# FFN2's linear term moved from a VectorE pass to a ScalarE line and an adding DMA

## What was changed

FFN2's term a1 * h of the numerator was multiplied and added by VectorE, reading PSUM (numerator_end). Now ScalarE writes it into a new tile `ramp`, as a fourth pass over the PSUM tile, and a DMA on GpSimd's queue adds `ramp` into `num`. The PSUM tile is freed by the ScalarE pass (s_ramp). `ramp` is one buffer: the next pass waits for the DMA before (s_joined), and so does VectorE's divide. It acts in all steps but the last of block 14 and those of block 15, which had such a sum by DMA already.

```diff
@@ semaphores and tiles @@
+        ramp = sb("ramp", [P, 2 * NT])
...
-        s_num = sem("s_num")
+        s_ramp = sem("s_ramp")
+        s_joined = sem("s_joined")
@@ GpSimd @@
+            def add_ramp(b, i):
+                n = b * STEPS + i
+                pool.wait_ge(s_m1, n + 1)
+                pool.wait_ge(s_ramp, n + 1)
+                pool.dma_start(num[:, i % 4, :], ramp[:, :], accum_op=ALU.add).then_inc(s_joined, 16)
+
+            for n in range((NB - 1) * STEPS - 1):
+                add_ramp(n // STEPS, n % STEPS)
             add_product(NB - 2, STEPS - 1)
@@ TensorE, in2 (and the like in out2) @@
                 elif borrows_y2(b, i) or borrows_y2(b, i - 1):
-                    when(pe, s_num, b * STEPS + i - 1)
+                    when(pe, s_ramp, b * STEPS + i - 1)
                 else:
-                    when(pe, s_num, b * STEPS + i)
+                    when(pe, s_ramp, b * STEPS + i)
@@ ScalarE @@
+            def ramped(b, i):
+
+                n = b * STEPS + i
+                when(act, s_joined, n * 16)
+                nc.scalar.activation(ramp[:, :], flat(hidden2(b, i)), ACT.Copy, scale=aneg[:, 1:2])\
+                    .then_inc(s_ramp, 1)
...
                         square(b - 1, i - 1)
                         slope(b - 1, i - 1)
                         scaled_abs(b - 1, i - 1)
+                        ramped(b - 1, i - 1)
                     if i == 0 and have(b - 2):
                         square(b - 2, STEPS - 1)
                         slope(b - 2, STEPS - 1)
                         scaled_abs(b - 2, STEPS - 1)
+                        ramped(b - 2, STEPS - 1)
@@ VectorE @@
-            def numerator_end(b, i):
-
-                n = b * STEPS + i
-                u = num[:, i % 4, :]
-                dve.wait_ge(s_m1, n + 1)
-                dve.wait_ge(s_abs, n + 1)
-                nc.vector.scalar_tensor_tensor(u, flat(hidden2(b, i)), aneg[:, 1:2], u, ALU.mult, ALU.add)\
-                    .then_inc(s_num, 1)
...
+                dve.wait_ge(s_joined, 16 * (b * STEPS + i + 1))
                 nc.vector.scalar_tensor_tensor(gate2(b, i), num[:, i % 4, :], aneg[:, 0:1], den[:, i % 4, :],
                                                ALU.add, ALU.mult).then_inc(s_g2, 1)
...
                         numerator_start(b - 1, i - 1)
-                        if i % 2 == 1:
-                            denominator(b - 1, i - 1)
-                        numerator_end(b - 1, i - 1)
-                        if i % 2 == 0:
-                            denominator(b - 1, i - 1)
+                        denominator(b - 1, i - 1)
...
                         numerator_start(b - 2, STEPS - 1)
-                        numerator_end(b - 2, STEPS - 1)
```

More of the change, by code:

```diff
@@ L494, in out2 @@
                 if i == 0 and (only1(b) or late(b)):
-                    pe.wait_ge(s_num, LAG - 1 if only1(b) else b * STEPS + STEPS - 1)
+                    pe.wait_ge(s_ramp, LAG - 1 if only1(b) else b * STEPS + STEPS - 1)
                 out_proj(1, result(b)[0], gate2(b, i), i, s_out2_late if late(b) else s_out2)
```

## The program it belongs to

```python
def _moe_ref(x, w_in, w_out):
    h = x @ w_in
    g = h * (1.0 / (1.0 + np.exp(-h)))
    return (g @ w_out).astype(np.float32)

def _moe2_ref(x, w_in, w_out, a, b):
    h = x @ w_in
    h2 = h * h
    h3 = h2 * h
    P = a[0] + a[1] * h + a[2] * h2 + a[3] * h3
    Q = 1.0 + np.abs(b[0]) * np.abs(h) + np.abs(b[1]) * h2
    g = P / (Q + 1e-06)
    return (g @ w_out).astype(np.float32)
```

## The kernel as it stood

| | before |
|---|---|
| measured time, median of 3 runs | 1315.17 us (1313.95 to 1315.81) |
| profiled execution, its own time | 1316.16 us |
| its span | 1314.4 us |
| TensorE (PE) busy | 1293.6 us, 98% |
| VectorE (DVE) busy | 1180.0 us, 90% |
| ScalarE (ACT) busy | 1018.7 us, 78% |
| GpSimd (POOL) busy | 10.8 us, 1% |
| granted TensorE clock, mean | 0.999 |

### One profiled run, no edit

How to read it: one execution, slowest core, us unless ns; L and a number is a source line. 1 busy time by engine, 2 the same in 40 slices (tenths; PEclk the granted TensorE clock), 3 DMA queues, 4 the chain that set the end, 5 groups by cost and what they waited for, 6 DMA issues and landing times.

```text
span 1314.4 us, 18275 instructions
## 1 busy us (share of the span) xinstructions
PE 1293.6 (98%) x6942; PEld 1178.7 (90%) x6942; DVE 1180.0 (90%) x1136; ACT 1018.7 (78%) x1027; POOL 10.8 (1%) x18
## 2 busy tenths in 40 slices
PE   8989999999999999999999999999999999999988
PEld 7878999999999999999999999999999999999878
DVE  7996998989989899898989989899898998987997
ACT  3586887877877877977878877777878779778896
POOL 0000000000000000000000000000000000000011
PEclk9999999999999999999999999999999999999999
DMA  9200000000000000000000000000000000000044
GB/s 277 76 31 0 1 13 30 12 30 0 12 30 12 30 0 16 26 12 30 12 30 0 12 30 12 30 0 12 30 12 30 0 32 10 12 0 13 1 80 88
DMA packets 12672, 35.60 MB, mean 27 GB/s; under 512 B 1390, under 2 KB 5998, under 8 KB 12268
## 3 DMA queue, kind: packets, MB, share of 16 engines
q1 hardware_dynamic: 11356, 30.60, 7.0%
q0 software_dynamic: 1296, 4.72, 1.9%
HBM read 24.31 MB, written 6.29 MB: 23 GB/s over the span
## 4 chain that ended last, share of the span: by engine, by line
PE 91%; ACT 5%; DVE 2%; issue 1%; DMA 0%; SPq 0%; ACTq 0%; DVEq 0%
PE y L404 47%; PE h L395 41%; ACT inv L638 1%; ACT num L616 1%; ACT den L630 1%; ACT sq L606 0%; PE h L368 0%; PE y L368 0%; ACT wout L623 0%; DMA late_g<-in_x_dram 0%; ACT g L598 0%; DVE late_g L838 0%; PE y L395 0%; PE y L423 0%; PE y L428 0%
## 5 line engine op out<-in xcount | busy, mean ns | idle before, releaser
L404 PE MATMUL y<-wout,g 128*128 128x192 f32 x2048 | 353.5, 326 | 0.0
L404 PEld LDWEIGHTS y<-wout,g 128*128 128x128 f32 x2048 | 338.1, 190 | 8.8
L404 PE MATMUL y<-wout,num 128*128 128x192 f32 x1904 | 328.9, 326 | 0.0
L404 PEld LDWEIGHTS y<-wout,num 128*128 128x128 f32 x1904 | 313.0, 190 | 0.5
L598 ACT ACTIVATE g<-h 128x1024 f32<-128x1024 f32 x128 | 131.5, 1027 | 171.0 <-PE h L395 160.3
L779 DVE TENSOR_TENSOR num<-num,sq 128x1024 f32<-128x1024 f32 x128 | 156.5, 1223 | 68.1 <-ACT num L616 68.0
L395 PE MATMUL h<-x_a_hi,win_a_hi 128*128 128x512 f32 x504 | 175.6, 430 | 14.7 <-ACT g L598 5.9
L803 DVE SCALAR_TENSOR_TENSOR den<-den,inv 128x1024 f32<-128x1024 f32 x127 | 150.0, 1219 | 31.3 <-ACT inv L643 31.3
L606 ACT ACTIVATE sq<-h 128x1024 f32<-128x1024 f32 x124 | 126.6, 1021 | 60.9 <-PE h L395 60.5
L796 DVE SCALAR_TENSOR_TENSOR den<-sq,babs,den 128x1024 f32<-128x1024 f32 x128 | 163.6, 1278 | 3.7 <-ACT den L630 3.3
L395 PE MATMUL h<-x_a_hi,win_a_lo 128*128 128x512 f32 x504 | 156.7, 392 | 0.0
(11 more groups left out here) (105 smaller groups left out, 1111.1 us busy)
## 6 DMA issues: line engine op xcount, KB each, us to landing
late_g<-in_x_dram SPq DMA_DIRECT2D x14, 960.0 KB, 4.7
out_dram<-y2s SPq DMA_DIRECT2D x15, 384.0 KB, 2.3
wout<-num POOLq DMA_DIRECT2D x7, 512.0 KB, 4.5
late_g<-in_weight_gen_dram SPq DMA_DIRECT2D x1, 1568.0 KB, 11.7
wout<-in_moe_w_out_dram SPq DMA_DIRECT2D x4, 384.0 KB, 8.0
wout<-in_moe_w_out_dram SPq DMA_DIRECT2D x1, 1536.0 KB, 21.7
num<-in_moe_w_in_dram SPq DMA_DIRECT2D x4, 256.0 KB, 6.9
num<-in_moe_w_in_dram SPq DMA_DIRECT2D x8, 128.0 KB, 7.1
```

The lines of the kernel that those rows point to most:

```text
L404: last = nc.tensor.matmul(y[:, j // 2, (j % 2) * D:(j % 2 + 1) * D], g[:, q * NT + j * P:q * NT + (j + 1) * P], wout[n][:, f, :], start=(f ...
```

## Measured

The edit cost 2.3% of the run time.

The kernel takes 1345.74 us (median of 4 runs, 1345.09 to 1346.51) against 1315.04 us before, measured beside it: a ratio of 1.0233, 95% interval [1.0218, 1.0248]. It is slower by 30.7 us. The profiled execution took 1345.09 us, its span is 1343.3 us (before: 1316.16 and 1314.4 us, so 28.9 us between the spans).

A forecast was written before the change was run, and what follows sets the result against it. TensorE was taken to bound the steady blocks, with ScalarE's chain deciding at block turns. Some 1.95 us of new wait per block over 13 blocks is 25 us: 1315.2 + 25 = 1340 us, range 1329 to 1348 us.

The forecast's parts named there:

- What bounds the kernel: Steady blocks: TensorE bounds, busy except one 0.27 us wait per block; VectorE has room, ScalarE too on average.
- SiLU as the thing waited for: Block turn: FFN1's step 1 matmul needs SiLU's end; rival says otherwise, 1312 us; faster by over 0.2% has chance 0.06.
- the one chain: Block turn, ScalarE from split of x1 at 605.20 to SiLU's end at 620.72, with a single gap of 0.23 us.
- The price per turn: Block turn: two ramps add 2.22 us; less gap 0.23 and margin 0.05, some 1.95 us new TensorE wait.
- a margin: Block turn: TensorE's first matmul of FFN1's step 1 starts 0.05 us after SiLU ends, taken off the added time.
- 13 turns: The added wait counted over 13 blocks, 25 us in all.
- a few us for other places: Small extra stalls in step 4, or a gain in the first blocks, would move the forecast by a few us.
- The step 4: Step 4, where ScalarE also drains y2: small extra stalls could move the time by a few us.
- The adding DMA: Each step: lands in about 4.5 us inside a step of about 10 us, so the single ramp buffer frees in time.
- The wait that was removed: TensorE's 0.27 us per block for VectorE's last read of FFN2's PSUM tile: removal gives nothing, lying before the ScalarE chain.

## Review

### Why the prediction was right, and what it sized wrongly

**The main cause.** The kernel lost 30.7 us, most of it because the added passes lengthen the chain that TensorE waits for at the turn of a block. In its step 7 and the next block's step 0, ScalarE ran one chain without slack: split of x1, three passes over FFN2's tile, two estimates, three passes again, SiLU, with two table loads. TensorE's next in-projection, which needs the tile that SiLU reads, started 0.05 us after it. The change puts a fourth pass into each of the two sets. The chain grew from 15.57 to 17.20 us, a block from 79.58 to 81.25 us, and 14 turns of 1.67 us make 23.4 of the 28.9 us between the spans. With VectorE's pass put back in steps 6 and 7 alone, the kernel took 1322.1 us and a block 79.59 us; with the new pass in steps 6 and 7 alone it took 1340.0 us and a block 81.24 us. The place decides, not the amount. With step 0's SiLU moved ahead of the four passes, and the same work done, it took 1332.6 us and a block 80.26 us.

**What bounds the kernel.** The prediction said that TensorE bounds it and that VectorE has room, so that taking work off VectorE gives nothing. That held: VectorE lost 140 us of work, and its waiting for the estimates rose from 31 to 151 us before one group of instructions alone, while the kernel became slower.

**SiLU as the thing waited for.** The prediction followed the one chain that the profile of before showed at its end. In the kernel after, that chain still ends last: the in-projection starts 0.05 us behind SiLU, after a wait of 0.69 us. But a second chain through the same ramp ends only those 0.69 us ahead of it, and the prediction didn't follow that one. The ramp of step 6 delays the estimates by 1.0 us, VectorE refines them, and only then, in program order, drains y1 for the transposes that TensorE does before the in-projection. Before, no transposes waited for that drain; now they did, 0.74 us of TensorE's time. With SiLU moved ahead of the passes the kernel took 1332.6 us, and the transposes still waited for the drain; with the drain moved up too it took 1325.7 us. So taking away SiLU's wait gives back only 0.99 of the 1.67 us per block, and both moves together 1.45. The drain moved up alone was not run; by the rows it would give little, because SiLU ends later.

**The price per turn.** Predicted were 1.95 us of new wait (two passes of 1.11 us, less a gap of 0.23 and a margin of 0.05); measured 1.67. A pass took 1.12 us in its row but held the chain up by 1.00 us: the scaled Abs starts at 618.60 and the ramp at 619.60, so the next pass starts before the last one ends. And where the chain became tight, the gap of 0.23 us ahead of the square turned into an overlap of 0.09 us. So 2 x 1.00 - 0.23 - 0.09 = 1.68 us; hundredths between the other rows make it 1.63, the growth of the chain in the trace. The 0.05 us that the prediction took off as a margin was none: in the kernel after, too, the in-projection starts 0.05 us behind the end of SiLU (632.46 and 632.51).

**The end.** The prediction counted 13 turns, 25 us, and left a few us for other places. Its 13 comes from waits counted from 150 us on, behind the first turn; there are 14 turns. Block 15 adds about 5.4 us, which the sum did not hold. There, from step 4 on, FFN2's out-projections of block 14 are put off to the end, so a step is shorter for TensorE, and ScalarE with its passes over block 14 sets the pace: TensorE's longest wait for SiLU is 3.37 us instead of 1.20. With the passes of steps 6 and 7 and all those of block 14 put back on VectorE the kernel took 1317.0 us, against 1322.1 with steps 6 and 7 alone put back and 1315.7 before. So 25 us were forecast, and 23.4 us at the turns with 5.4 us in block 15 were found. That 25 and 23.4 lie so close is in part luck: the price was too high by 0.28 us and the count too low by one turn. The step 4 that the prediction named for small stalls (ScalarE drains y2 in step 3) cost nothing: with the passes of steps 0 to 5 left on ScalarE a block took 79.59 us, as before.

**The adding DMA.** The prediction said that it lands in time and costs nothing in the steady blocks. With all DMAs left out (and so the linear term) a block took 81.24 us against 81.25. Only once, in block 15, did a ramp wait for its buffer, 1.05 us.

**The wait that was removed.** No run took away TensorE's 0.27 us per block for VectorE's numerator alone. That it gave nothing is read from the timeline, as forecast: it lies in the stretch whose length the ScalarE chain sets.

The page "ScalarE: Activation LUTs" of the Trainium skill (section on table sets) says that cheap functions such as copy and abs are in every table set, so an added Copy should need no load of its own. The traces agree: 123 table loads of 1283 ns before and after. The chain grew by the passes only.

### What to carry to other kernels

An engine's busy share says nothing about where it has room: ScalarE was 78% busy, and exactly at the turn of a block it had none. Before moving a pass to such an engine, follow its own program order through the tightest stretch of a period and compare the end with the start of the instruction that needs it; if the consumer starts 0.05 us behind that end, as here both before and after, the chain is on the path even if no wait is listed. Then follow everything else that the longer chain feeds, here another engine's in-order work behind it, because a second chain that ends nearly as late keeps a part of the loss when the first is mended.

### What the runs showed of the hardware

Consecutive ScalarE passes of 128 x 1024 overlap by about 0.1 us in this trace: a scaled pass that starts at 618.60 us has a row of 1.12 us, and the next one starts at 619.60, so it costs its chain 1.00 us.

After TensorE's 3.37 us wait in block 15 the granted clock fell. Of these rows by stretch (us, then busy us and instructions of PE, PEld, DVE, ACT and POOL, granted TensorE clock, DMA share, GB/s), the first is of the kernel before, behind its wait of 1.20 us at this place; the second, of the kernel after, covers the matmuls right behind the wait of 3.37 us, the third what follows:

```profile
1230.00:1236.00 6.00, 6.00 (x29) 5.19 (x30) 5.23 (x6) 4.96 (x6) 0.00 (x0) 1.00 0.00 0
```

```profile
1256.00:1260.00 4.00, 3.82 (x10) 3.06 (x11) 3.12 (x4) 4.00 (x5) 0.00 (x0) 0.57 0.00 0
1260.00:1270.00 10.00, 10.00 (x55) 9.14 (x54) 5.71 (x5) 8.45 (x9) 1.72 (x2) 1.00 0.42 80
```

For most of these 4 us the clock was at the lower of its two levels, 1.2 GHz, and a pair of in-projection matmuls took 1.05 us instead of 0.62; by 1260 us it was 2.4 GHz again. Before, the clock stayed at 1.00 there. So part of block 15's loss is a slower TensorE behind a longer wait: its first four pairs behind the wait took 3.47 us (1256.18 to 1259.65), against 1.94 us for four pairs of the same kind at the higher clock (1238.24 to 1240.18), and ScalarE then waited 1.31 us for TensorE.

The added DMA traffic, 0.32 of the DMA engines against 0.05, made neither TensorE's nor VectorE's instructions slower: the out-projection's matmuls have a mean of 326 ns before and after, and VectorE's products (L798, before L779) 1223 and 1224 ns. The page "DMA: Bandwidth & Descriptors" of the Trainium skill (section on the anatomy of one DMA) gives 2.0 us plus bytes / 436e3 for a DMA on GpSimd's queue, 3.2 us as an estimate for 512 KB. These adding DMAs took 4.5 us to land, so for them the measured number is the one to plan with.
